# Linear attention ahead of two gated layers: queries times keys-and-values in quarters of the array, in 13 steps for 20

**Trace summary.** The page is one execution under the profiler, slowest core; times in us unless marked ns, Lnnn a source line. Parts: engine busy times, 40 slices in busy tenths (PEclk is TensorE's granted clock), DMA queues, the critical chain, the costliest instruction groups (busy, mean ns, idle before and its releaser), DMA issues.

```text
span 871.2 us, 16810 instructions
## 1 busy us (share of the span) xinstructions
PE 858.0 (98%) x6007; PEld 839.9 (96%) x6007; DVE 667.2 (77%) x1310; ACT 522.9 (60%) x1062; POOL 19.4 (2%) x69
## 2 busy tenths in 40 slices
PE   7999999999999999999999999999999999999998
PEld 4799999999999999999999999999999999999998
DVE  4987788864888895989996888895677885676673
ACT  5866665554666575666575565574666565656453
POOL 1111110000000000000000000000000000000000
PEclk9999999999999999999999999999999999999999
DMA  9782258895678892799982345785446586445276
GB/s 340 255 301 83 90 174 326 316 322 191 227 248 302 270 307 74 254 313 328 355 276 98 134 159 196 236 289 145 145 146 218 195 290 168 145 146 212 79 241 196
DMA packets 96519, 191.43 MB, mean 220 GB/s; under 512 B 6836, under 2 KB 47028, under 8 KB 96436
## 3 DMA queue, kind: packets, MB, share of 16 engines
q1 hardware_dynamic: 96356, 190.28, 64.5%
q10 hardware_dynamic: 80, 0.07, 0.0%
HBM read 147.85 MB, written 42.47 MB: 218 GB/s over the span
## 4 chain that ended last, share of the span: by engine, by line
PE 93%; DMA 3%; DVE 2%; SPq 1%; issue 1%; ACT 0%; POOLq 0%; POOL 0%; DVEq 0%; ACTq 0%
PE psum L1023 57%; PE psum L1113 16%; PE psum L1111 10%; PE psum L1059 5%; PE psum L943 2%; PE psum L961 1%; PE psum L900 1%; PE psum L920 1%; DMA q_in<-in_q_dram 1%; DMA wo_raw<-in_moe_w_out_dram 1%; DMA wo<-wo_dram 1%; SPq L619 0%; DVE w_lo L1651 0%; DVE t_raw L1680 0%; DVE normed L1568 0%
## 5 line engine op out<-in xcount | busy, mean ns | idle before, releaser
L1023 PE MATMUL psum<-x_hi,w_hi 128*128 128x384 f32 x1008 | 341.2, 339 | 1.1 <-DVE x L1591 0.6
L1023 PE MATMUL psum<-x_hi,w_lo 128*128 128x384 f32 x1008 | 337.8, 335 | 0.0
L1023 PE MATMUL psum<-x_lo,w_hi 128*128 128x384 f32 x1008 | 337.2, 335 | 0.0
L1023 PEld LDWEIGHTS psum<-x_hi,w_hi 128*128 128x128 f32 x1008 | 189.2, 188 | 5.1 <-issue 2.8
L1023 PEld LDWEIGHTS psum<-x_lo,w_hi 128*128 128x128 f32 x1008 | 189.4, 188 | 0.0
L1023 PEld LDWEIGHTS psum<-x_hi,w_lo 128*128 128x128 f32 x1008 | 189.2, 188 | 0.0
L1361 ACT ACTIVATE h_parts<-h 128x384 fp32r<-128x384 f32 x188 | 96.7, 522 | 77.0 <-PE psum L1113 37.4
L1651 DVE TENSOR_TENSOR w_lo<-s_raw,w_hi 128x512 fp32r<-128x512 f32 x144 | 98.6, 686 | 52.4 <-ACT w_hi L1256 52.3
L1113 PE MATMUL psum<-wo,h_parts 128*128 128x256 f32 x1134 | 136.5, 283 | 0.0
L1113 PEld LDWEIGHTS psum<-wo,h_parts 128*128 128x128 f32 x1134 | 136.4, 192 | 0.0
L1651 DVE TENSOR_TENSOR w_lo<-w_raw,w_hi 128x512 fp32r<-128x512 f32 (+1 forms) x144 | 79.3, 551 | 65.1 <-ACT w_hi L1256 65.0
(11 more groups left out here) (101 smaller groups left out, 799.7 us busy)
## 6 DMA issues: line engine op xcount, KB each, us to landing
wo<-wo_sums_dram SPq DMA_DIRECT2D x60, 512.0 KB, 4.4
wo<-wo_dram SPq DMA_DIRECT2D x57, 512.0 KB, 5.3
s_raw<-s_dram SPq DMA_DIRECT2D x48, 512.0 KB, 4.9
s_dram<-s_raw SPq DMA_DIRECT2D x24, 512.0 KB, 3.8
wo_dram<-wo SPq DMA_DIRECT2D x24, 512.0 KB, 7.3
w_raw<-in_moe_w_a_dram SPq DMA_DIRECT2D x18, 512.0 KB, 3.5
w_raw<-in_moe_w_b_dram SPq DMA_DIRECT2D x18, 512.0 KB, 4.1
wo_sums_dram<-wo SPq DMA_DIRECT2D x9, 1024.0 KB, 8.2
```

Source lines behind the costliest of these rows:

```text
L1023: last = pe.matmul(to[:, 0:HT], w[:, u % 2, at, c, :], xx[:, i, c, :], start=(OPENS[i] and c == 0 and n_pass == 0), stop=(c == 1 and n_pas ...
```

**Starting point.**

| what | value |
|---|---|
| time | 874.84 us, median of 3 |
| span of the profiled execution | 871.2 us |
| TensorE matmul (PE) busy | 858.0 us, 98% |
| VectorE (DVE) busy | 667.2 us, 77% |
| ScalarE (ACT) busy | 522.9 us, 60% |
| GpSimd (POOL) busy | 19.4 us, 2% |
| chain that ended last | PE 93%, DMA 3%, DVE 2% |
| granted TensorE clock | full in all 40 slices |

**Computes.**

```python
# q, k, v: (4, 8, 576, 64) float32
kv  = einsum('bhsd,bhse->bhde', k, v)
out = einsum('bhsd,bhde->bhse', q, kv)
out = out / sqrt(mean(out * out, axis=-1) + 1e-06) * g_norm
x = out.transpose(0, 2, 1, 3).reshape(2304, 512)
x = ((x @ w_a) * (x @ w_b)) @ w_out                  # d_ff = 1536
x = (sigmoid(x @ w_gate) * (x @ w_val)) @ w_out2     # d_ff = 1536
```

**Patch.** A step may now take two shares (4 heads by 4 rows each) at once, or one, or the ninth row: 13 steps. The copies of keys-and-values are no longer laid out with zero blocks; each engine makes two of them for four. Queries times keys-and-values run as 64x64 quarters. Squares and scaled values have one buffer for two; transposes of a double step use banks 4 and 5, its products two banks at once. The early order of all engines is new.

```diff
-    STEPS = QUARTERS * HEAD_GROUPS + 1
-    ALL_STEPS = BATCHES * STEPS
+    STEP_PARTS = [(0, ((0, 0), (0, 1))), (0, ((1, 0), (1, 1))), (1, ((0, 0),)), (0, ()), (1, ((1, 0),)),
+                  (1, ((0, 1), (1, 1))), (1, ())]
+    STEP_PARTS += [(b, parts) for b in range(2, BATCHES) for parts in (((0, 0), (1, 0)), ((0, 1), (1, 1)), ())]
+    ALL_STEPS = len(STEP_PARTS)
-    LATE = 7
+    LATE = 5
-    KV_LATE_AT = {1: (2, 0), 2: (2, 1), 13: (3, 0), 14: (3, 1)}
-    QUERY_AT = {4 + 15 * n // 4 + 2 * (n == 3): LATE + n for n in range(ALL_STEPS - LATE)}
+    KV_LATE_AT = {1: (2, 0), 2: (2, 1), 16: (3, 0), 17: (3, 1)}
+    QUERY_AT = {4: 5, 11: 6, 18: 7, 25: 8, 32: 9, 37: 10, 44: 11, 51: 12}
     ATTEND_AT = {k + 1: s for k, s in QUERY_AT.items()}
-    X_AT = {k + (6 if k == 11 else 5): s for k, s in QUERY_AT.items()}
+    X_AT = {k + (6 if STEP_PARTS[s][1] else 4): s for k, s in QUERY_AT.items()}
+    ROOT_AT = {k + (3 if STEP_PARTS[s][1] else 2): s for k, s in QUERY_AT.items()}
+    NORMAL_AT = {k + (4 if STEP_PARTS[s][1] else 3): s for k, s in QUERY_AT.items()}
...
-            kv = sb("kv", [P, 2, HEADS, P], F32, first)
-            squares = sb("squares", [P, 2, D], F32, first)
-            normed = sb("normed", [P, 2, D], F32, first)
-            qT = sb("qT", [P, 2, D], F32, first)
+            kv = sb("kv", [P, 2, HEADS, DH], F32, first)
+            qT = sb("qT", [P, 2, BLOCKS * P], F32, first)
+            squares = sb("squares", [P, BLOCKS * P], F32, first)
+            normed = sb("normed", [P, BLOCKS * P], F32, first)
...
+        T_BANKS = (4, 5)
+        def q_banks(s):
+            return T_BANKS if blocks_of(s) == BLOCKS else T_BANKS[:1] if s != 3 else T_BANKS[1:]
+        def x_banks(s):
+            return T_BANKS if blocks_of(s) == BLOCKS else T_BANKS[1:] if s in (2, 4) else T_BANKS[:1]
+        ATT_BANKS = {1: (2, 3), 3: (2, 3)}
+        def att_banks(s):
+            return ATT_BANKS.get(s, (6, 7))
...
             def attend(s):
-                for head in range(GROUP):
-                    for half in range(2):
-                        rows = slice(half * ROWS, (half + 1) * ROWS)
-                        ...
-                            at = (2 * (head // 2) + half) * P + head % 2 * ROWS
-                            to, heads = bank[att_place(s)][rows, head * P:(head + 1) * P], kv[:, b % 2, group * GROUP + head, :]
-                        last = pe.matmul(to, qT[:, s % 2, at:at + ROWS], heads, start=True, stop=True,
-                                         tile_position=(0, half * ROWS))
+                for n, (group, _) in enumerate(parts):
+                    pe.wait_ge(qT_ready, q_copies(s) - len(parts) + n + 1)
+                    for head in range(GROUP):
+                        for r2 in range(2):
+                            rows = slice(r2 * DH, (r2 + 1) * DH)
+                            for rr in range(2):
+                                at = (4 * n + 2 * (head // 2) + rr) * P + head % 2 * ROWS
+                                to = bank[att_banks(s)[r2]][rr * ROWS:(rr + 1) * ROWS, (GROUP * n + head) * DH:(GROUP * n + head + 1) * DH]
+                                last = pe.matmul(to, qT[rows, s % 2, at:at + ROWS], kv[rows, b % 2, group * GROUP + head, :],
+                                                 start=True, stop=True, tile_position=(r2 * DH, rr * ROWS))
+                if rest(s):
+                    for head in range(GROUP):
+                        for group in range(HEAD_GROUPS):
+                            at = (2 * group + head // 2) * P + head % 2 * ROWS
+                            to = bank[att_banks(s)[0]][group * ROWS:(group + 1) * ROWS, head * DH:(head + 1) * DH]
+                            last = pe.matmul(to, qT[DH:P, s % 2, at:at + ROWS], kv[DH:P, b % 2, group * GROUP + head, :],
+                                             start=True, stop=True, tile_position=(DH, group * ROWS))
...
             def copy_kv(b, groups):
-                for c in range(2):
-                    for half in (slice(0, DH), slice(DH, P)):
-                        act.activation(kv_block(b, 0, c, groups, half), kv_made(b, 0, c, groups), ACT.Copy).then_inc(kv_even_ready, 1)
+                for half in (slice(0, DH), slice(DH, P)):
+                    act.activation(kv_block(b, 0, groups, half), kv_made(b, 0, groups), ACT.Copy).then_inc(kv_even_ready, 1)
             def square(s):
-                act.wait_ge(att_done, 2 * (s + 1))
+                act.wait_ge(att_done, 4 * (s + 1))
+                if s:
+                    act.wait_ge(sum_ready, s)
...
             def invert(s), normalise(s):
-                if s >= 2:
-                    dve.wait_ge(xT_done, s - 1)
+                if s:
+                    dve.wait_ge(xT_done, s)
...
@@ TensorE, early order
             keys_times_values(0, 0)
             transpose_g()
             transpose_q(0)
-            transpose_q(1)
             attend(0)
             keys_times_values(0, 1)
+            transpose_q(1)
+            attend(1)
+            transpose_x(0)
+            keys_times_values(1, 0)
             transpose_q(2)
-            attend(1)
             transpose_q(3)
             attend(2)
-            transpose_q(4)
-            transpose_x(0)
-            attend(3)
-            keys_times_values(1, 0)
-            transpose_x(1)
-            transpose_q(5)
-            attend(4)
-            transpose_q(6)
-            keys_times_values(1, 1)
-            attend(5)
-            transpose_x(2)
-            attend(6)
-            transpose_x(3)
-            product(0, 0, 0)
+            transpose_x(1)
+            attend(3)
+            keys_times_values(1, 1)
+            transpose_q(4)
+            transpose_x(2)
+            attend(4)
+            product(0, 0, 0)
+            transpose_x(3)
+            open_bank()
+            product(0, 1, 0)
             transpose_x(4)
-            transpose_x(5)
-            transpose_x(6)
-            product(0, 1, 0)
             keys_times_values(2, 0)
...
@@ VectorE, early order up to the products of tokens
             copy_kv(0, FIRST_HEADS)
+            for n in range(4):
+                sum_weights(1, n)
             sum_squares(0)
+            invert(0)
+            split_w(1, 0)
             copy_kv(0, LAST_HEADS)
-            invert(0)
-            sum_weights(1, 0)
-            sum_weights(1, 1)
             normalise(0)
+            split_w(1, 1)
             sum_squares(1)
...
```

More of the change, by code:

```diff
@@ L117, in attention_and_two_layers @@
         wo_raw = sb("wo_raw", [P, 2, D])
[L118 to L123, removed]
+        correction = sb("correction", [P, 2, 2 * BLOCKS])
+        inv_rms = sb("inv_rms", [P, 2, 2 * BLOCKS])
+        columns = sb("columns", [P, 4, 16])
         g_col, eps, root_out = columns[:, 0, 0:1], columns[:, 1, 0:1], columns[:, 2, 0:1]
@@ L167, in kv_copies, with kv_banks, kv_made @@
-        def kv_copies(b, group):
-            return 8 * b + 4 * (group + 1) if b < EARLY_BATCHES else 8 * EARLY_BATCHES + 4 * (b - EARLY_BATCHES + 1)
+        T_BANKS = (4, 5)
+        def kv_banks(b):
+            return (0, 1) if b < EARLY_BATCHES else T_BANKS
+        def kv_made(b, c, groups):
+            first, second = kv_banks(b)
+            made = psum[c * DH:(c + 1) * DH, first:second + 1, groups.start * DH:groups.stop * DH]
+            return made.rearrange("p i (g e) -> p i g e", e=DH)
@@ new lines, in kv_block, with rest, blocks_of, groups_of @@
+        def kv_block(b, c, groups, half):
+            return kv[half, b % 2, :, :].rearrange("p (g c i) e -> p c i g e", c=2, i=2)[:, c, :, groups, :]
+        def kv_copies(b, group):
+            return 2 * (2 * b + group + 1 if b < EARLY_BATCHES else 2 * EARLY_BATCHES + b - EARLY_BATCHES + 1)
+        def rest(s):
+            return not STEP_PARTS[s][1]
+        def blocks_of(s):
+            return 4 * len(STEP_PARTS[s][1]) or 2
+        def groups_of(s):
+            return 2 * blocks_of(s)
@@ L171, in q_loads, with q_copies @@
+        def q_banks(s):
+            return T_BANKS if blocks_of(s) == BLOCKS else T_BANKS[:1] if s != 3 else T_BANKS[1:]
+        def x_banks(s):
+            return T_BANKS if blocks_of(s) == BLOCKS else T_BANKS[1:] if s in (2, 4) else T_BANKS[:1]
+        def q_copies(s):
+            return sum(len(q_banks(i)) for i in range(s + 1))
         def q_loads(b):
             return 16 * (2 * (b // 2 + 1) + (2 if b == 3 else 0))
[L175 to L181, removed]
@@ L198, in xT_place, with as_made @@
[L198 to L206, removed]
+                return bank[first][:, 0:GROUP * DH]
+            return psum[:, first:second + 1, 0:blocks_of(s) * DH]
+        def as_made(s, ap):
+            return ap if rest(s) else ap.rearrange("p (r n) -> p r n", r=2)
@@ new lines, in late_turns @@
+        def late_turns():
+            for k in range(7, 7 * OUT_FROM):
+                if k in KV_LATE_AT and KV_LATE_AT[k][1] == 0:
+                    yield "kv", KV_LATE_AT[k][0]
```

(117 more changed lines are left out.)

189 lines of the change are left out of this document (84 added, 105 removed).

**Forecast.** TensorE was taken as the limit from about 34 us on, with no single engine setting the pace before. From 874.8 us, 4.8 us late and 1.7 us early were subtracted: 868.3 us, range 864.5 to 873.0 us.

**Effect.** Slower: a run takes 2.4% more time than it did.

The changed kernel takes 897.07 us (median of 4, 893.74 to 899.31) against 875.38 us before: ratio 1.0243, 95% interval 1.0216 to 1.027. It is 21.7 us slower; the forecast was 868.3 us. The profiled executions span 871.2 and 897.0 us, 25.8 us apart; that of the changed kernel was the slowest of its four runs (899.31 us), 2.2 us above their median.

A forecast was written before the change was run, and what follows sets the result against it.

The forecast's parts named there:

- The saving itself: Queries times keys-and-values: a share in quarters takes about 0.54 us for 1.02, saving 0.48 us on each of 16 shares.
- the 4.8 us saved on the ten late shares: Behind the products, where TensorE is the limit: ten shares save 0.48 us each, 4.8 us, all on the path.
- 1.7 us of gain forecast: Early part: six shares save 2.9 us at most; counted as 1.7 us after lighter ScalarE and VectorE and opposing costs.
- the longer chain, the single buffers and the extra weight splitting: Early part: longer square-to-scaling chain, one buffer for squares and scaled tile, more splitting before first products; no separate sizes.
- The prediction's strongest rival: Eight late steps each make TensorE wait about 1 us, early order gains nothing: 878 us; slower by over 0.2%: chance 0.08.

**Why the prediction was wrong.**

**The outcome.** The kernel became 21.7 us slower, 897.07 us for 875.38, where 868.3 us were forecast and 873.0 was the upper end. The main cause is idle time: TensorE, which stood still for 13.2 us of 871.2, stood still for 36.2 us of 897.0. It now waits for the chain of each attention step and stops for its own code, with its clock at half behind several of the early gaps. Of the 25.8 us between the profiled spans (that of the changed kernel was its slowest run), 14.0 us lie ahead of the start of the eighth product, 6.8 us from there to the first product with the third weight (the first projection), and 4.9 us behind that.

**The late attention steps: shown.** The loss is the place of the transposes back of the double steps. With only these transposes, and the copies that empty their banks, moved back by two products, the kernel took 886.74 us, 10.3 us less (ratio to the kernel before 1.0132 for 1.0243). The stretch from the eighth product to the first projection fell from 87.8 to 80.4 us, for 81.0 before the change. In the changed kernel TensorE reached the transpose 0.7 to 1.4 us before VectorE had scaled the tile, and then waited up to 0.4 us until ScalarE had emptied the shared banks. From 60 to 160 us it was idle for 11.2 us, for 0.6 before. The 4.9 us behind the first projection are waits for weight loads in the main; they went to 0.4 us in the run with later transposes, but stood between 1.2 and 2.6 us in two others that kept the first place, so no run ties them to the place.

**The saving itself was sized right.** The prediction took a share (4 heads by 4 rows) of queries times keys-and-values in quarters at 0.54 us for 1.02 us. It measured 0.55 to 0.6 us at full clock (two shares in 1.09 to 1.21 us). The step that failed is the next one: that the 4.8 us saved on the ten late shares all lie on the path. Between the eighth product and the first projection TensorE was idle for 10.6 us where it had been idle for 0.8. Even with the later transposes, where it was busy 5.0 us less (about 1 us of it a share that had moved ahead of the eighth product), 4.5 us more idle time came with it (5.3 for 0.8 us). A full engine tells what a shorter instruction is worth only while every wait that feeds it keeps its slack.

**The early part: 1.7 us of gain forecast, 14.0 us of loss measured.** The prediction named the longer chain, the single buffers and the extra weight splitting, and still counted a gain. This step failed too: the 1.7 us were a net estimate without a sum behind them. TensorE was idle for 16.8 us ahead of the eighth product, for 7.9 before, and busy for 5.1 us more. What the prediction put at nothing is the number of instructions: it counted twice as many of them for a share and gave them no price beyond their own length. A double step (two shares at once) in quarters has 128 records (64 products and 64 weight loads) in 1.1 us, where the two single ones had 64 in 2 us. TensorE's code comes in loads of 16 KB, and in the changed kernel it stopped for 5.3 us together after records 449, 705, 961 and 1473 (products, weight loads and semaphore waits counted), in or shortly behind series of 64x64 instructions. Each of these stops ended 1.2 to 1.7 us after the end of a 16 KB load on the instruction queue. That the count matters shows in two runs. In the kernel before, 192 extra quarter records in a place where TensorE had been waiting made it stop for 2.29 us after record 449 and for 3.71 us after record 1985, and the kernel took 883.77 us for 874.83. With two more warm-up products in the changed kernel the first stop still came after record 449. How much of the early loss the count explains is less sure. With the queries times keys-and-values ahead of the first products put back to wide instructions, the first product started 5.2 us sooner and the eighth 3.2 us sooner, 1.1 us of both because the loads of keys and values came sooner in that execution; the whole time, 896.54 us, did not fall, as stops after records 1217 and 1985 took their place.

The Trainium skill ("Runtime: NRT & Kernel Launch", section on instruction fetch mechanics) says that code is refilled in 16 KiB blocks of 256 instructions and that crossing a boundary is mostly hidden. The spacing of 256 agrees with these traces; "mostly hidden" agrees with the kernel before, where no crossing shows a stop, but not with dense series of quarter instructions, where a crossing cost 0.67 to 3.71 us.

**The clock.** It was granted at half for 17.0 us of the first 50 (0.66 of full from 10 to 25 us and from 40 to 50 us: a mean of 0.66 is half clock for 0.68 of the time, so 25 x 0.68). There the same transposes took 1.97 us for 1.09. The prediction had taken the full clock for given. If TensorE had been busy all through these 17.0 us, they would cost 8.5 us; that is an estimate and an upper bound. With two more warm-up products the first half-clock stretch went and the time at half fell to 10.2 us, but the stops for code grew from 5.3 to 7.9 us and the kernel took 898.34 us, no less. So no run shows what the clock costs by itself.

**The other side of the forecast.** The prediction's strongest rival was that each of the eight late steps makes TensorE wait about 1 us, for 878 us in all. That is the right mechanism for the late part, and near its size (9.8 us more idle time up to the first projection). It took the early order as giving nothing at worst, and gave slower a chance of 0.08.

**What stays open.** Of the early 14.0 us, wide instructions gave back 2 to 3 us up to the eighth product. The rest are waits for scaled tiles (3.3 us, for 1.2 before), for ScalarE's and VectorE's copies, the code stops that stay or move, half-clock work, and one share more done ahead of the eighth product (about 1 us with its transposes); no run separates them. Twenty small steps with quarters lost 12.3 us early too. With wide instructions in their six early full steps they still lost 9.0 us, with 5.4 us of waits for attention banks, which that kernel takes two at a step. The Trainium skill ("TensorEngine Tiling (Array Packing)", gotcha on PSUM pressure) says that different row tiles write to different banks; this kernel does it that way, and no run here tried another.

**What to carry to other kernels.**

When an instruction on a full engine is made shorter, redo the places of everything that feeds it: a transpose put at a fixed place between products has to move back when its step doubles, and here two places were worth 10.3 us of the kernel's time, 7.4 us of them between the products where the steps stand. Count instructions as well as columns: splitting TensorE's work into quarters made nearly four times as many records per us (128 in 1.1 us for 64 in 2 us), and a stop for code can then appear at a block boundary, here one in 256 records, also far behind the edit. Look for "issue" idle in mid-series, and for the granted clock behind it, before the array time saved is booked.

**What was not expected of the hardware.**

- TensorE stops for code at fixed record counts (products, weight loads and semaphore waits together): after 449 in six of these kernels, then at distances of 256 or multiples (705, 961, 1217, 1473, 1985). In or shortly behind a dense series the stops cost 0.67 to 3.71 us, and TensorE went on 1.2 to 1.7 us after the end of a 16 KB load on the instruction queue.
- A stop depends on what stands at the boundary: the kernel before crosses the same counts without one, and with 192 records more, placed early, it stopped twice.
- Removing instructions can move a boundary onto a dense place as adding them can: with 192 records fewer in the changed kernel the stops after 449, 705 and 961 went, and 2.70 us after 1217 and 2.29 us after 1985 came.
- A half-clock stretch also stands where TensorE had been idle only in pieces: in the changed kernel 1.99 and 0.87 us near 40 us came ahead of keys times values that took 2.20 us for 1.28.
